# Keys laid out as 64 local and 32 global columns in turn, a query buffer for each pair of heads, second-layer loads inside the batch loop, output by token tile

**Trace summary.** The page is one execution under the profiler, slowest core; times in us unless marked ns, Lnnn a source line. Parts: engine busy times, 40 slices in busy tenths (PEclk is TensorE's granted clock), DMA queues, the critical chain, the costliest instruction groups (busy, mean ns, idle before and its releaser), DMA issues.

```text
span 345.3 us, 7949 instructions
## 1 busy us (share of the span) xinstructions
PE 321.7 (93%) x2985; PEld 227.1 (66%) x2985; DVE 207.0 (60%) x426; ACT 138.7 (40%) x292; POOL 77.9 (23%) x88
## 2 busy tenths in 40 slices
PE   7789999999999898979898999999999999999991
PEld 4467767777777683433423468888888888888880
DVE  3758978988986455320511885566666556566660
ACT  1445765756667331010302655452224332532520
POOL 0516556465455000000000886300000000000000
PEclk9989999999999999899999999999999999999997
DMA  7998998999999996679999800030003000300202
GB/s 256 365 345 293 364 301 343 361 302 370 341 383 424 419 391 250 249 309 370 421 376 387 328 0 2 0 122 3 0 0 122 2 0 0 124 1 0 93 4 65
DMA packets 22420, 73.23 MB, mean 212 GB/s; under 512 B 7220, under 2 KB 8180, under 8 KB 18676
## 3 DMA queue, kind: packets, MB, share of 16 engines
q1 hardware_dynamic: 21348, 72.31, 56.3%
q0 software_dynamic: 896, 0.23, 0.3%
q10 hardware_dynamic: 144, 0.26, 0.2%
HBM read 68.08 MB, written 4.46 MB: 210 GB/s over the span
## 4 chain that ended last, share of the span: by engine, by line
PE 77%; DVE 8%; DMA 5%; issue 3%; SPq 2%; ACT 1%; DVEq 0%
PE ps L801 17%; PE ps L798 17%; PE ps L716 5%; PE ps L540 5%; PE ps L585 4%; PE ps L775 4%; PE ps L745 4%; DMA qT<-q_t 3%; PE ps L577 3%; DMA vg<-vg_t 3%; PE ps L556 2%; PE ps L635 2%; PE ps L550 2%; PE ps L531 2%; DVE sc L1058 2%
## 5 line engine op out<-in xcount | busy, mean ns | idle before, releaser
L801 PE MATMUL ps<-wlo,gg 128*128 128x512 f32 x204 | 80.5, 395 | 0.0
L798 PE MATMUL ps<-whi,gg 128*128 128x512 f32 x204 | 80.2, 393 | 0.0
L1209 DVE SCALAR_TENSOR_TENSOR nt<-uu,ps 128x512 f32<-128x512 f32 (+2 forms) x80 | 48.5, 607 | 49.5 <-ACT uu L960 48.4
L960 ACT ACTIVATE uu<-ps 128x512 f32<-128x512 f32 (+2 forms) x80 | 42.8, 537 | 84.7 <-PE ps L775 81.2
L438 POOL TENSOR_TENSOR sc<-sc,mx 128x640 f32<-128x640 f32 x32 | 40.1, 1254 | 54.6 <-DVE mx L1063 54.6
L1220 DVE TENSOR_TENSOR gg<-nt,ps 128x512 fp32r<-128x512 f32 (+2 forms) x80 | 47.9, 600 | 0.1
L798 PEld LDWEIGHTS ps<-whi,gg 128*128 128x128 f32 x204 | 38.4, 188 | 8.8
L801 PEld LDWEIGHTS ps<-wlo,gg 128*128 128x128 f32 x204 | 38.3, 188 | 8.0
L1058 DVE TENSOR_TENSOR sc<-ps,cst 128x640 f32<-128x640 f32 x32 | 26.2, 819 | 8.1 <-PE ps L540 4.2
L775 PE MATMUL ps<-cT,Pst 128*128 128x512 f32 (+2 forms) x80 | 29.0, 366 | 0.6 <-DVE gg L1220 0.5
L585 PEld LDWEIGHTS ps<-vv,eT 128*64 128x64 f32 x512 | 18.7, 138 | 15.8 <-issue 13.1
(11 more groups left out here) (122 smaller groups left out, 425.1 us busy)
## 6 DMA issues: line engine op xcount, KB each, us to landing
ring<-moe_w SPq DMA_DIRECT2D x6, 2048.0 KB, 9.1
kT<-k_t SPq DMA_DIRECT2D x16, 640.0 KB, 6.9
w<-moe_w SPq DMA_DIRECT2D x5, 2048.0 KB, 10.6
w<-moe_w SPq DMA_DIRECT2D x10, 1024.0 KB, 9.0
vv<-v_t SPq DMA_DIRECT2D x8, 1170.0 KB, 8.4
qT<-q_t SPq DMA_DIRECT2D x16, 256.0 KB, 6.1
win<-moe_w_in SPq DMA_DIRECT2D x4, 1024.0 KB, 17.0
wout<-moe_w_out SPq DMA_DIRECT2D x4, 1024.0 KB, 14.9
```

Of the source, the lines that this page charges most:

```text
L798: pe.matmul(o, g, hi, start=(c == 0), stop=False)
L801: mm = pe.matmul(o, g, lo, start=False, stop=(c == NC - 1))
L960: nc.scalar.activation(uu[c % 2][:, 0:width], cols(h_bank(i, c), width), ACT.Square, scale=(1.0 / 3) ** 0.5).then_inc(square_ready, 1)
L1209: nc.vector.scalar_tensor_tensor(out=nt[c % 2][:, 0:width], in0=uu[c % 2][:, 0:width], scalar=1.0, in1=cols(h_bank(i, c), width), op0=ALU. ...
```

**Timings so far.**

| what | before |
|---|---|
| median of 3 runs | 348.76 us |
| the profiled execution | 347.07 us |
| its span | 345.3 us |
| PE busy in the span | 321.7 us (93%) |
| DVE / ACT / POOL busy | 207.0 / 138.7 / 77.9 us |
| DMA packets, bytes | 22420, 73.23 MB |
| packets under 512 B | 7220 |
| mean granted clock of PE | 0.983 |
| wait of the matmuls of L577 for vg | 0.6 us |
| key, query, value load, issue to landing (median) | 6.9, 6.1, 8.4 us |
| last chunk: store of tile 0 issued at, of tile 1 issued at | 337.70, 338.69 us |

**Reference program.**

```python
s_g = scale * q_g @ [k_g, k_l].T;  out_g = softmax(s_g) @ [v_g, v_l]
s_l = scale * q_l @ [k_g, k_l].T, local part masked to |i - j| <= 32
out_l = softmax(s_l) @ [v_g, v_l]
x = [out_g, out_l] as 4*544 = 2176 tokens x 512
logits = x @ phi                       # 512 x 32 (8 experts x 4 slots)
slot_input = softmax(logits, tokens).T @ x
slot_out[e] = relu(slot_input[e] @ w1[e]) @ w2[e]     # 512 -> 1024 -> 512
y = softmax(logits, slots) @ slot_out
h = y @ w_in                           # 512 -> 2048
out = (h - tanh(h)) @ w_out            # 2048 -> 512
```

**Patch.** Each key buffer holds, for one pair of heads, nine pieces of 64 local keys with the 32 global keys between them, 832 columns in place of eight overlapping spans of 128 local and 32 global keys, 1280 columns. A window of 160 columns that starts at column 96 t holds the same 128 local and 32 global keys as before; the mask and the operand of the exponential follow the new order of columns. Queries have four buffers and wait for the same pair of the batch before. In the first batch the queries of pair 2 are issued ahead of the keys of pair 3. The repeated global values are stored with the head index inside, so that each load writes one run of 1,040 bytes a partition in place of four of 260. The second-layer weights of experts 0 to 2 are loaded inside the loop. The output is written by 128-token tiles in the kernel's own token order (local tokens of all batches, then global ones) and put in the reference's order after the launch. The store of tile 0 of the last chunk is issued by SyncE in place of ScalarE.

```diff
--- before.py
+++ after.py
@@ -32,13 +32,12 @@
     c[:, C_ID:C_ID + P] = np.eye(P)
     q = np.arange(P)[:, None] % 64
 
-    a = np.concatenate([np.arange(128), np.full(32, -1)])[None, :]
+    a = np.concatenate([np.arange(64), np.full(32, -1), np.arange(64, 128)])[None, :]
     seen = (a < 0) | ((q <= a) & (a <= q + 2 * WINDOW))
     upper = np.arange(P)[:, None] >= 64
     first = seen & ~(~upper & (a >= 0) & (a < WINDOW))
     last = seen & ~(upper & (a >= 128 - WINDOW))
     for j, m in enumerate((first, seen, seen, last)):
-        m = np.roll(m, 32, axis=1) if j % 2 else m
         c[:, C_MASK + 160 * j:C_MASK + 160 * (j + 1)] = np.where(m, 0.0, MASKED / scale)
     row = np.arange(P)
     c[:, C_FOLD:C_FOLD + 32] = row[:, None] % 32 == np.arange(32)[None, :]
@@ -102,8 +101,8 @@
 
 
 
-        kT = [place(f"kT{n}", [P, 8, 160], F32) for n in range(4)]
-        qT = [place(f"qT{n}", [P, SL], F32) for n in range(2)]
+        kT = [place(f"kT{n}", [P, 832], F32) for n in range(4)]
+        qT = [place(f"qT{n}", [P, SL], F32) for n in range(4)]
         qgT = place("qgT", [P, 4, SG], F32)
         vv = [place("vv0", [P, 4, 9, D + 1], F32)]
         vg = [place("vg0", [P, 4, 4, D + 1], F32)]
@@ -274,11 +273,10 @@
             return NH * i + head_of(k)[2] + 1
 
 
-        out_b = out.rearrange("(b s) d -> b s d", b=NB)
+        out_tiles = out.rearrange("(n p) d -> n p d", p=P)
 
         def out_tile(i, t):
-            b, r = (i - 1, t) if not isinstance(i, int) else divmod(FIRST[i - 1] + t, 4)
-            return out_b[b, SG + P * r:SG + P * (r + 1), :]
+            return out_tiles[4 * (i - 1) + t if not isinstance(i, int) else FIRST[i - 1] + t]
 
         block = ctx.enter_context(nc.Block())
 
@@ -298,12 +296,12 @@
             def keys(i, pr):
 
                 sp.wait_ge(scores_ready, U * (i - 1) + GQ[pr // 2] + 1)
-                sp.dma_start(kT[pr][:].rearrange("p t n -> p (t n)"), k_t[i - 1, pr]).then_inc(qk_loaded[pr], 16)
+                sp.dma_start(kT[pr][:], k_t[i - 1, pr]).then_inc(qk_loaded[pr], 16)
 
             def queries(i, pr):
 
-                sp.wait_ge(scores_ready, U * (i - 1) + (7, 9, 12, 14)[pr])
-                sp.dma_start(qT[pr % 2][:], q_t[i - 1, pr]).then_inc(qk_loaded[pr], 16)
+                sp.wait_ge(scores_ready, U * (i - 1) + (2, 4, 7, 9)[pr])
+                sp.dma_start(qT[pr][:], q_t[i - 1, pr]).then_inc(qk_loaded[pr], 16)
 
             def global_queries(i):
                 sp.wait_ge(scores_ready, U * i)
@@ -314,7 +312,7 @@
                 sp.wait_ge(weighed_ready, U * (i - 1) + GQ[qd] + 1)
                 sp.dma_start(vv[qd][:].rearrange("p h c d -> p (h c d)"), v_t[i - 1, qd]).then_inc(v_loaded[qd], 16)
                 for j in range(4):
-                    sp.dma_start(vg[qd][SG * j:SG * j + SG, :, j, :], vg_t[i - 1, qd]).then_inc(v_loaded[qd], 16)
+                    sp.dma_start(vg[qd][SG * j:SG * j + SG, j, :, :], vg_t[i - 1, qd]).then_inc(v_loaded[qd], 16)
 
             keys(1, 0)
             queries(1, 0)
@@ -325,8 +323,8 @@
             sp.wait_ge(zeros_ready, 2)
             values(1, 0)
             keys(1, 2)
+            queries(1, 2)
             keys(1, 3)
-            queries(1, 2)
             queries(1, 3)
             values(1, 1)
             sp.dma_start(phi_sb[:], phi.rearrange("(f p) s -> p f s", p=P)).then_inc(phi_loaded, 16)
@@ -342,9 +340,8 @@
                 values(i + 1, 0)
                 queries(i + 1, 2)
                 queries(i + 1, 3)
+                load_w2(sp, i - 1, w2_loaded, ring2[:, bass.ds(i - 1, 1)])
                 values(i + 1, 1)
-            for e in range(3):
-                load_w2(sp, e, w2_loaded, ring2[:, e:e + 1])
 
             sp.wait_ge(weighed_ready, U * NB + GQ[0] + 1)
             sp.wait_ge(scores_ready, U * (NB + 1))
@@ -406,8 +403,9 @@
             for t in range(CHUNKS[3]):
                 store(4, t)
 
+            store(5, 0)
             sp.wait_ge(last_copied, 1)
-            sp.dma_start(out_b[:, 0:SG, :], oo[1][:]).then_inc(out_stored[1], 16)
+            sp.dma_start(out_tile(5, 1), oo[1][:]).then_inc(out_stored[1], 16)
             for t in range(4):
                 stores = sum(n > t for n in CHUNKS)
                 sp.wait_ge(out_stored[t], 16 * (1 + stores))
@@ -515,8 +513,7 @@
 
             def seen_keys(pr, t):
 
-                a = 160 * t - SG * (t // 2 % 2)
-                return kT[pr][:].rearrange("r t n -> r (t n)")[:, a:a + 160]
+                return kT[pr][:, 96 * t:96 * t + 160]
 
             def scores(k):
                 bank = scores_ps(k)
@@ -526,7 +523,8 @@
                         for j in range(4):
                             pr = 2 * (k // 5) + j // 2
                             r = slice(64 * (j % 2), 64 * (j % 2) + 64)
-                            keys = kT[pr][r, 7, 64:64 + SG] if part else kT[pr][r, 0:8:2, 0:P]
+                            own = kT[pr][r, 0:768].rearrange("r (b n) -> r b n", n=96)[:, :, 0:64]
+                            keys = kT[pr][r, 768:768 + SG] if part else own
                             o = ps[32 * j:32 * j + 32, bank + part, 0:SG if part else 512]
                             mm = pe.matmul(o, qgT[r, pr, :], keys, start=True, stop=True)
                     mm.then_inc(scores_ready, 1)
@@ -537,7 +535,7 @@
                         for par in range(2):
                             r = slice(64 * par, 64 * par + 64)
                             o = ps[64 * (t % 2):64 * (t % 2) + 64, 2 * par + j // 2, 160 * (j % 2):160 * (j % 2) + 160]
-                            mm = pe.matmul(o, qT[pr % 2][r, 64 * t:64 * t + 64], seen_keys(pr, t)[r], start=True, stop=True)
+                            mm = pe.matmul(o, qT[pr][r, 64 * t:64 * t + 64], seen_keys(pr, t)[r], start=True, stop=True)
                             if t == 7:
                                 mm.then_inc(scores_ready, 1)
 
@@ -574,7 +572,7 @@
                 else:
                     h = head_of(k)[2] % 4
                     pe.wait_ge(gprobsT_copied, U * i + k + 1)
-                    pe.matmul(cols(6 + k % 2, 4 * (D + 1)), et[:, 512:640], vg[qd][:, h].rearrange("p j d -> p (j d)"),
+                    pe.matmul(cols(6 + k % 2, 4 * (D + 1)), et[:, 512:640], vg[qd][:, :, h, :],
                               start=True, stop=False, skip_group_check=True)
                     pe.wait_ge(probsT_copied, U * i + k + 1)
                     for t in range(8):
@@ -869,10 +867,10 @@
                     act.wait_ge(lowered_ready, lowered(i, k))
                     act.wait_ge(probsT_ready, U * i + k - 1)
                     low = sc[head_of(k)[1]]
-                    local = bass.AP(tensor=low[:].tensor, offset=low[:].offset, ap=[low[:].ap[0], [320, 2], [192, 2], [1, P]])
-                    both = low[:].rearrange("p (b n) -> p b n", b=2)[:, :, P:P + 2 * SG]
-                    nc.scalar.activation(e[:, 0:512].rearrange("p (b a n) -> p b a n", b=2, a=2), local, ACT.Exp, scale=SCALE)
-                    nc.scalar.activation(e[:, 512:640].rearrange("p (b n) -> p b n", b=2), both, ACT.Exp, scale=SCALE
+                    local = bass.AP(tensor=low[:].tensor, offset=low[:].offset, ap=[low[:].ap[0], [160, 4], [96, 2], [1, 64]])
+                    shared = low[:].rearrange("p (j n) -> p j n", j=4)[:, :, 64:96]
+                    nc.scalar.activation(e[:, 0:512].rearrange("p (j a n) -> p j a n", j=4, a=2), local, ACT.Exp, scale=SCALE)
+                    nc.scalar.activation(e[:, 512:640].rearrange("p (j n) -> p j n", j=4), shared, ACT.Exp, scale=SCALE
                                          ).then_inc(exp_ready, 1)
 
             def out_probs(i, k):
@@ -1020,8 +1018,6 @@
                 chunk_general(4, CHUNKS[3], 4)
                 chunk_general(5, CHUNKS[4], CHUNKS[3])
             results(5, 0)
-            act.wait_ge(out_copied, tiles_before(5) + 1)
-            act.dma_start(out_tile(5, 0), oo[0][:]).then_inc(out_stored[0], 16)
 
 
         @block.vector
@@ -1306,8 +1302,8 @@
 
     k, kg = head_dims_first(k_l), head_dims_first(k_g)
     padded = np.concatenate([kg, k, np.zeros_like(kg)], axis=3)
-    spans = [padded[..., 64 * t:64 * t + P] for t in range(8)]
-    k_t = np.concatenate([np.concatenate([s, kg], axis=3) for s in spans], axis=3)
+    pieces = [padded[..., 64 * t:64 * t + 64] for t in range(9)]
+    k_t = np.concatenate([a for piece in pieces for a in (piece, kg)][:-1], axis=3)
 
     one = np.ones((NB, NH, 1, 1), np.float32)
 
@@ -1343,4 +1339,6 @@
     shape = (nb * (sl + sg), inputs["moe2_w_out"].shape[1])
     args.append(nc.dram_tensor("out", shape, F32, kind="ExternalOutput").ap())
     program(nc, *args)
-    return launch(nc, [arrays], core_ids=[0]).results[0]["out"]
+    rows = launch(nc, [arrays], core_ids=[0]).results[0]["out"]
+    own, shared = rows[:nb * sl].reshape(nb, sl, -1), rows[nb * sl:].reshape(nb, sg, -1)
+    return np.concatenate([shared, own], axis=1).reshape(shape)
```

**After the run.** New time over old: 0.9698, so faster.

| | before | after |
|---|---|---|
| median | 348.69 us (347.54 to 348.81, 4 runs) | 341.49 us (336.58 to 343.85, 4 runs) |
| ratio | | 0.9698, 95% interval 0.9624 to 0.9772 |
| the profiled execution, its span | 347.07 us, 345.3 us | 343.73 us, 341.8 us |
| mean granted clock in it | 0.983 | 0.981 |
| DMA packets, MB | 22420, 73.23 | 19361, 69.56 |

Ratios leave out executions more than 1.5% above the shortest of their kernel, here the two longest of the changed kernel's four, so that 0.9698 (10.5 us) states too much, while the medians and means take in all. The executions of the changed kernel spread widely, and two more sets of six were taken later. Over all sixteen, the median is 339.5 us and the mean 339.9 us; seventy-three executions of the kernel before, taken beside the experiments, have a median of 348.1 and a mean of 348.1 us.

The account below looks back on a forecast made before the run. PE was taken to bound the attention loop and transfers only its start; 1.3 + 2.3 + 1.4 + 0.6 = 5.6 us, less 0.8 us taken back, gave 344.0 us, range 341.3 to 347.0.

Parts of the forecast that it names:

- The last store is issued as late as before.: End of the kernel: the last store's issue stays as late as before; no gain was counted there.
- The second pair earlier: Start of attention: two shorter key loads are 0.46 MB, at 356 GB/s 1.3 us, so the second pair is there earlier.
- The wait for the third pair's queries and the slow stretch behind it: Start of attention: PE's 2.3 us wait and the 1.4 us slow stretch at a lower granted clock both go.
- The later wait for the global values: Attention, after the start: a wait of 0.6 us should go with the earlier queue.
- 0.8 us taken back for the first softmaxes: Start of attention: 0.8 us deducted from the gain, since first softmaxes on DVE and ACT set part of the pace.
- The loop did not come to wait for its transfers: Attention loop: transfers per batch go from 8.5 to 9.7 MB, deadlines have some 8 us to spare, nothing should wait.
- The weights that arrive earlier: Behind the loop: PE waited for no weights there, so the second-layer weights' earlier arrival gives nothing.
- The rival: Attention loop: transfers bind at 357 GB/s, three batches take 7 us more, about 351 us; no separate chance given.

**Why the prediction was wrong.**

The forecast was 344.0 us, 4.8 us below before, with 341.3 us as the lower bound. The direction was right, the gain was near 8 us (mean 339.9 us over sixteen executions against 348.1 us). The main cause of the measured gain is the start of attention, about 4 us: fewer bytes stand ahead of the first queries, and with the shorter keys alone attention already ended at 112.86 us, where five traces with the old loads have a mean of 116.6 us. The main cause of the miss is the end of the output, 2 to 3 us that the forecast did not have.

**The step that failed: "The last store is issued as late as before."** The forecast took the end as unchanged because the last store is issued at the same point, and did not ask how long it takes to land. The old store writes four batches of 32 rows with one transfer. While it moves, the share of the sixteen DMA engines stands at 0.25, near 90 GB/s in its later part, and 256 KB at 90 GB/s are 2.9 us. That is what four of sixteen engines would show. The Trainium skill's page "DMA: Bandwidth & Descriptors" says in its section on why a DMA increments its semaphore by 16 that the number of engines is the largest one up to 16 that divides the slowest dimension of both sides; four batches outermost would give four engines. The trace's 0.25 agrees. Two runs show that the shape of the store makes the end long: with the output by 128-token tiles alone, the share reached 1.00 and the time from the last copy to the end was 4.3 us; with the old layout kept and the store merely cut into one of 32 rows for each batch, that time was 5.5 us and the share 0.69, although three more issues were added. In six traces with the old store the time from the last copy to the end was 7.1 to 7.7 us (mean 7.4), in nine with the output by tiles it was 3.6 to 5.5 us (mean 4.3): 3.1 us less. The changed kernel itself, without any further edit, lies at the long side of the nine: 5.2 to 5.5 us in three traces, 2.1 us less than the 7.4 us. In its profiled execution a small rest still came at 7 GB/s from 340 us on; why it lands later than in four of its variants (3.6 us) is open. Which engine's queue stores the other tile does not matter to it: 7.1 us with that change alone in the kernel before, 4.3 us with it undone in the changed kernel.

**The second pair earlier, forecast 1.3 us, measured nothing.** The reasoning was that two shorter key loads bring the second pair's queries 1.3 us earlier. The first global scores began at 13.3 to 14.1 us in the kernels with long keys and at 13.1 to 14.2 us in those with short ones. The scores of the second pair wait for DVE's mask of the first, whatever the transfer does. In the trace of before, a weight load of PE waited for the transfer until 10.62 us and its matmul for DVE's mask until 10.65 us; the forecast read only the first of the two.

**The wait for the third pair's queries and the slow stretch behind it, forecast 2.3 + 1.4 us.** The mechanism was right, and the size is that of one execution. In the profiled executions they were worth 16.42 - 12.47 = 3.95 us between the first two global scores, slightly more than the 3.7 us of the sum. Over five traces with the old loads that step took 14.4 to 16.4 us, mean 15.2 us, so that the gain is 2.7 us on average: the wait (1.1 to 2.3 us) is there in every one, but the fall of the clock right behind it in two of five. The step took 16.4 and 16.2 us in these two and 14.4 to 14.6 us in the others, so that such a fall costs about 1.9 us. The bytes do most of it. With the shorter keys alone attention ended at 112.86 us, with four query buffers and the new order of the first loads alone at 114.69 us, with both at 112.56 us, and in the changed kernel at 112.1 to 112.9 us.

**The later wait for the global values, forecast 0.6 us, measured 0.7 us.** The step in which it stands took 12.7 to 13.5 us with the old loads (mean 13.1) and 12.39 us after.

**One thing that no term had.** In two of five traces with the old loads PE stood for 1.4 to 1.8 us at the unrolled last batch, for nothing the profile shows; in the three of the changed kernel it did not, while with the global values in their old place that step was 0.7 us longer again. That is 0.6 us of the mean end of attention, which was 116.6 us over the five and 112.6 us over the eight of the changed kernel and its variants. Why it comes and goes was not settled. Together: 2.7 + 0.7 + 0.6 = 4.0 us. The forecast's 4.8 us, all of it laid on attention (5.6 us of terms, less 0.8 us taken back for the first softmaxes), was thus near for attention, though composed otherwise: that the 1.3 us that never came and the 0.8 us taken back partly cancel is luck.

**What was right.** The loop did not come to wait for its transfers: at 386 to 402 GB/s, where 346 to 357 GB/s were moved before, each step took 12.4 us as before. The weights that arrive earlier gave nothing: with the three second-layer loads put back behind the loop the median was 339.46 us. No wait hangs on the short packets of the global values: with them put back the median was 340.12 us over four executions. The rival, in which the loop's transfers bind at 357 GB/s and the time comes to 351 us, fell by its own condition, since the DMA engines moved up to 402 GB/s.

**What of the 8 us stays open.** Attention's 4.0 us and the end's 2.1 to 3.1 us are 6.1 to 7.1 us of 8.1 us, and the changed kernel's spread leaves an uncertainty of 0.6 us in its mean. Between attention and the last copy, executions at full clock took 219.0 us before and 218.7 us after with the second-layer loads put back, so the change does not touch that part except through the clock. With falls of the clock it takes up to 223.7 us, in both kernels' families. A steadier clock after the change can carry part of what is left, and the executions give its size as an estimate: the mean granted clock is 0.983 over the seventy-three executions of before and 0.990 over the sixteen after. One minus the clock, times the span, is 6.0 us before and 3.5 us after. Of these 2.5 us, some 1.1 us lie in the idle end, which the mean counts too (2.2 to 2.4 us of it in three traces with the old store, 0.7 to 1.4 us in the three of the changed kernel), and 0.7 us in the fall at the start, both counted above. Some 0.7 us lie elsewhere. Why the clock falls less often there is not shown. The store by SyncE is no cause that the runs show: with it alone in the kernel before the median was 346.68 us, and that kernel with no edit at all came to 347.13 us when it was run again. With it undone in the changed kernel the mean was 342.1 us, not 339.9 us, at a mean clock of 0.985, not 0.990, and the clock is an estimated 1.6 us of these 2.2 us.

**What to carry to other kernels.**

Read the last store by its landing, not by its issue: where the DMA share stands at 0.25 while one transfer is all that moves, look at its outermost dimension, since a last store of four pieces cost 2 to 3 us that an output in the order of the tiles gives back. When the start waits for a transfer, count the bytes queued ahead of it, and check which other wait ends just before: taking the transfer forward helps only up to that one. The clock that a wait of PE may cost behind it is a chance, not a term: it fell behind the same wait in two of five traces. Before two kernels are compared by their mean clock, see how much of it is the idle end.

**What the runs showed of the hardware.**

- The granted clock decides single executions of one kernel: spans of 334.3 us at 0.999 and 342.0 us at 0.981. At the fall at the start of the kernel before it went from 2.4 to 1.2 GHz (granted 0.50 from 20 to 22 us), after PE had stood idle from 16.4 to 18.7 us. The Trainium skill's page "TensorE: Matmul & The Clock Gate" says in its part on the clock gate that activity is what releases the throttle. The trace agrees with it at the start: PE was at work again from 18.7 us, and the clock was granted in full from 24 to 26 us. Not every fall has such a pause ahead of it: between 120 and 200 us of the changed kernel's profiled execution no wait of PE for another engine is over 1.0 us, and the clock fell there three times. The idle matmuls agree too: with seven more of them in gaps of mostly under 1 us the mean clock was 0.996 or more in six executions, where sixteen without them have 0.979 to 0.999. Part of the mean is the idle end (one minus the clock adds up to 1.4 us there in the profiled execution of the changed kernel, to 0.1 us in the one with the seven).
- One store with an outermost dimension of four took 0.72 us to issue against 0.33 us, and 0.25 of the DMA engines' time against up to 1.00.
- The loop moved 402 GB/s over 20 us beside a PE that was 99% busy, with no wait of PE for a transfer.
- PE paused 1.8 us (1.4 us in another trace) without a releaser at the passage from the loop to its unrolled last round, in two of five traces with the old loads.
